# Fused attention and feed forward: the subtractions for the low parts of the probabilities and of v move from GpSimd to VectorE

## What was changed

The two functions of GpSimd that subtract are gone, and VectorE subtracts right behind its own rounding, under the same semaphores. GpSimd keeps the splits of weights and the stores of the output.

```diff
             def round_v(b, s):
...
                 nc.vector.tensor_copy(v_hi[i][:, :, cols], v_nat[i][:, :, cols]).then_inc(v_hi_ready, 1)
+                dve.wait_ge(v_hi_ready, n + 1)
+                nc.vector.tensor_sub(v_lo[i][:, :, cols], v_nat[i][:, :, cols],
+                                     v_hi[i][:, :, cols].bitcast(F32)).then_inc(v_ready, 1)
 
             def round_prob(b, s, u):
...
                 nc.vector.tensor_copy(prob_hi[u][:, :, :], prob[u][:, :, :]).then_inc(prob_hi_ready, 1)
+                dve.wait_ge(prob_hi_ready, n2 + 1)
+                nc.vector.tensor_sub(prob_lo[u][:, :, :], prob[u][:, :, :],
+                                     prob_hi[u][:, :, :].bitcast(F32)).then_inc(prob_lo_ready, 1)
...
         @block.gpsimd
-            def split_v(b, s):
-                i, n = s % 2, b * H + s
-                cols = v_cols(i)
-
-                pool.wait_ge(v_hi_ready, n + 1)
-                nc.gpsimd.tensor_tensor(v_lo[i][:, :, cols], v_nat[i][:, :, cols],
-                                        v_hi[i][:, :, cols].bitcast(F32), ALU.subtract).then_inc(v_ready, 1)
-
-            def low_prob(b, s, u):
-                n2 = 2 * (b * H + s) + u
-
-                pool.wait_ge(prob_hi_ready, n2 + 1)
-                nc.gpsimd.tensor_tensor(prob_lo[u][:, :, :], prob[u][:, :, :],
-                                        prob_hi[u][:, :, :].bitcast(F32), ALU.subtract).then_inc(prob_lo_ready, 1)
-
...
-                    split_v(b, s)
-                    if s == 0:
-                        gap(b, plan[s][0])
-                    low_prob(b, s, 0)
-                    if s:
-                        gap(b, plan[s][0])
-                    gap(b, plan[s][1])
-                    low_prob(b, s, 1)
-                    gap(b, plan[s][2])
+                    for items in plan[s]:
+                        gap(b, items)
```

## What the kernel has to compute

```python
# q, k, v: (4, 12, 448, 64); cap: scalar
scores = (1 / sqrt(64)) * q @ k.T
scores = cap * tanh(scores / cap)
attn = exp(scores - max(scores)); attn = attn / (sum(attn) + 1e-09)
x = (attn @ v) transposed and reshaped to (1792, 768)
# w_in: (768, 2048); w_out: (2048, 768)
h = x @ w_in
g = where(h > 0, h, exp(min(h, 0)) - 1)
out = g @ w_out
```

## The kernel as it stood

| | before |
|---|---|
| median of 3 runs | 771.23 us |
| the profiled execution's own time | 772.25 us |
| its span | 770.4 us |
| TensorE (PE) busy | 728.9 us, 95% |
| VectorE (DVE) busy | 518.2 us, 67% |
| ScalarE (ACT) busy | 355.6 us, 46% |
| GpSimd (POOL) busy | 267.8 us, 35% |
| granted TensorE clock, mean | 0.973 |
| PE busy, DVE busy, clock from 140 to 190 us | 42.5, 43.3 of 50 us, 0.93 |
| the same from 190 to 340 us | 145.0, 115.1 of 150 us, 0.99 |
| the same from 340 to 500 us | 156.7, 114.2 of 160 us, 0.98 |
| the same from 500 to 640 us | 140.0, 99.1 of 140 us, 1.00 |

### Its profile

The page is one execution under the profiler, slowest core; times in us unless marked ns, Lnnn a source line. Parts: engine busy times, 40 slices in busy tenths (PEclk is TensorE's granted clock), DMA queues, the critical chain, the costliest instruction groups (busy, mean ns, idle before and its releaser), DMA issues.

```text
span 770.4 us, 9432 instructions
## 1 busy us (share of the span) xinstructions
PE 728.9 (95%) x3546; PEld 642.4 (83%) x3546; DVE 518.2 (67%) x716; ACT 355.6 (46%) x478; POOL 267.8 (35%) x163
## 2 busy tenths in 40 slices
PE   7969897988899998999999998999999999999997
PEld 6545587877799988999999997999999998999996
DVE  4759887888876687888855475879875466554000
ACT  5959565555565535445645433554644541110000
POOL 2212165555775743333433341423343351000000
PEclk8989899999999999999999998999999999999999
DMA  5252447657476577556545436655655426667542
GB/s 121 54 159 60 95 163 237 205 186 229 145 265 221 204 252 215 164 171 221 190 144 182 156 106 180 198 182 187 205 166 164 158 94 201 229 216 272 206 179 71
DMA packets 118236, 135.88 MB, mean 176 GB/s; under 512 B 69328, under 2 KB 94352, under 8 KB 112048
## 3 DMA queue, kind: packets, MB, share of 16 engines
q1 hardware_dynamic: 117232, 131.16, 52.8%
q0 software_dynamic: 960, 4.13, 2.0%
HBM read 104.60 MB, written 30.67 MB: 176 GB/s over the span
## 4 chain that ended last, share of the span: by engine, by line
PE 81%; DVE 10%; DMA 5%; SPq 2%; issue 1%; ACT 1%; POOL 1%; DVEq 0%
PE acc_ps L378 19%; PE acc_ps L379 19%; PE acc_ps L380 19%; PE s_ps L337 4%; PE s_ps L338 4%; DMA qk_nat<-in_k 4%; PE o_ps L351 3%; PE o_ps L366 3%; PE o_ps L367 3%; PE o_ps L368 3%; DVE g_hi L666 3%; PE qk_ps L326 2%; PE yt_ps L416 1%; DVE q_los L588 1%; SPq L229 1%
## 5 line engine op out<-in xcount | busy, mean ns | idle before, releaser
L767 POOL TENSOR_TENSOR prob_lo<-prob,prob_hi 112x896 fp32r<-112x896 f32 x72 | 158.7, 2205 | 132.9 <-DVE prob_hi L603 132.9
L378 PE MATMUL acc_ps<-x_hi,w_pair 128*128 128x448 f32 x384 | 145.1, 378 | 14.9 <-DVE g_lo L668 12.2
L379 PE MATMUL acc_ps<-x_lo,w_pair 128*128 128x448 f32 x384 | 143.7, 374 | 0.0
L380 PE MATMUL acc_ps<-x_hi,w_pair 128*128 128x448 f32 x384 | 143.2, 373 | 0.0
L378 PE MATMUL acc_ps<-g_hi,w_pair 128*128 128x448 f32 x384 | 141.6, 369 | 0.0
L379 PE MATMUL acc_ps<-g_lo,w_pair 128*128 128x448 f32 x384 | 141.1, 368 | 0.0
L380 PE MATMUL acc_ps<-g_hi,w_pair 128*128 128x448 f32 x384 | 141.0, 367 | 0.0
L492 ACT ACTIVATE prob<-s_ps,tanh_scale 112x896 f32<-112x896 f32 x84 | 84.7, 1009 | 69.1 <-PE s_ps L338 67.9
L521 ACT ACTIVATE e_sb<-acc_ps 128x448 f32<-128x448 f32 x64 | 34.8, 544 | 150.6 <-PE acc_ps L380 150.4
L378 PEld LDWEIGHTS acc_ps<-x_hi,w_pair 128*128 128x128 f32 x384 | 74.6, 194 | 23.9 <-POOL w_pair L773 10.1
L495 ACT ACTIVATE prob<-prob,cap_sb 112x896 f32<-112x896 f32 x84 | 87.8, 1045 | 2.7
(11 more groups left out here) (56 smaller groups left out, 1058.5 us busy)
## 6 DMA issues: line engine op xcount, KB each, us to landing
w_pair<-w_split SPq DMA_DIRECT2D x48, 768.0 KB, 4.8
w_pair<-w_split SPq DMA_DIRECT2D x36, 1024.0 KB, 5.0
w_split<-w_pair SPq DMA_DIRECT2D x16, 768.0 KB, 5.4
w_split<-w_pair SPq DMA_DIRECT2D x12, 1024.0 KB, 6.5
w_raw<-in_moe_w_in SPq DMA_DIRECT2D x16, 384.0 KB, 3.8
w_raw<-in_moe_w_out SPq DMA_DIRECT2D x12, 512.0 KB, 4.4
qk_nat<-in_q SPq DMA_DIRECT2D x48, 112.0 KB, 4.8
qk_nat<-in_k SPq DMA_DIRECT2D x48, 112.0 KB, 4.8
```

The costliest lines, as they stand in the source:

```text
L378: nc.tensor.matmul(acc[:, 0:S], wh, rows_hi(a), start=first and a == 0, stop=False)
L379: nc.tensor.matmul(acc[:, 0:S], wh, rows_lo(a), start=False, stop=False)
L380: last = nc.tensor.matmul(acc[:, 0:S], wl, rows_hi(a), start=False, stop=final and a == blocks - 1)
L767: nc.gpsimd.tensor_tensor(prob_lo[u][:, :, :], prob[u][:, :, :], prob_hi[u][:, :, :].bitcast(F32), ALU.subtract).then_inc(prob_lo_ready, 1)
```

## On the chip

Faster: a run takes 2.5% less time than it did.

| | before | after |
|---|---|---|
| median | 771.31 us | 751.64 us (750.37 to 752.30) |
| ratio of the times | | 0.9748, 95% interval 0.9730 to 0.9767 |
| span of the profiled execution | 770.4 us | 750.0 us |
| PE busy | 728.9 us | 719.4 us |
| DVE busy | 518.2 us | 544.3 us |

The account below looks back on a forecast made before the run. TensorE was taken to set the end, so only its gaps could be won: 4 us of the 12.2, 3 to 4 us of the 13.3 and 2 us of the clock, giving 771 - 10 = 761 us, range 753 to 770.

Parts of the forecast that it names:

- Only TensorE's gaps can be won; 12.2 us for the low part of g, 13.3 us for q and k: TensorE is busy 145.0 of 150 us from 190 to 340 us; 4 and 3 to 4 us of these waits go.
- Two us of the clock: From 140 to 196 us, where TensorE's granted clock is 0.93, 2 us come back.
- The stretch from 140 to 196 us counts: Stalled roundings, then a weight split and its store behind a low part of the probabilities, hold TensorE there.
- For all stretched VectorE operations 50 to 60 us of the excess go, net some 45 us more work: On VectorE, without GpSimd's 72 long operations, 50 to 60 us of stretching go; its load rises some 45 us net.
- The rounding of 5.67 us: VectorE's rounding of g, 0.41 us undisturbed, was said to take 5.67 us where two GpSimd operations run beside it.
- An estimate of 90 + 13 us for the new subtractions: On VectorE, 72 subtractions of about 1.25 us and 36 of about 0.36 us add 103 us.
- Its store stands ahead of the loads of q and k: Between 140 and 196 us, a weight chunk's store goes ahead of loads TensorE waits for; 3 to 4 of 13.3 us won.
- After 340 us about 1 us can be won: In the part of the kernel after 340 us, the change gains only about 1 us.
- The rival, that VectorE's fixed order puts 1.25 us ahead of every activation: Subtractions ahead of the feed forward's activation in 36 heads, a sixth exposed, cost some 7 us: 778 us; chance of slower 0.11.

## Review

### Why the change was faster, and by more than forecast

The forecast was 761 us, in 753 to 770; measured were 751.6 us, 19.7 us under the kernel before instead of 10. The way it went was as forecast, the size was not. The step that failed most is the term for TensorE's clock, put at 2 us, which measured 9.5; the two waits were put at 7 to 8 us together and gave 13.2, of which other waits took back some 2.

**The main cause.** TensorE sets the end, and up to about 280 us it waited for VectorE, whose instructions stood still while GpSimd subtracted. With GpSimd's old order put back as waits only, and its subtractions left out, 12.4 us of the 19.7 stayed (ratio 0.9839). With idle subtractions of the same sizes put in at the same places, whose result nobody reads, the kernel took 784.6 us instead of 761.0, and TensorE's wait for the low part of g rose from 5.7 to 22.3 us. The other 7 us came from GpSimd's order being free. Part of that is the store of a batch's output, which left 2.9 us ahead of the load of q instead of 1.1: in the kernel before, that store issued earlier and nothing else took 765.5 us against 773.3, ratio 0.9889. But with the old order put back as waits and the store early, 757.3 us were measured, only 1.9 us of the 7 by the ratio (0.9814, interval 0.9785 to 0.9844, against 0.9839), and in the traces of both kernels with the old order the lead is 8.1 and 8.2 us at 274 us, where the full change has 12.6. So the larger part of the order seems to lie ahead of the turns, where TensorE waits 2.7 and 3.1 us for k and after the full change not at all; the exact division is open.

**"Only TensorE's gaps can be won; 12.2 us for the low part of g, 13.3 us for q and k."** The gaps were the right ones: the forecast took 4 us of the first and 3 to 4 us of the second, and both waits fell by 6.6 us. But the sentence left out a second source, nearly as large. Of 20.4 us of span, 10.9 were idle time, and 9.5 were busy time, because the granted clock is back at 1.00 from 140 us on, where it had been 0.93 from 140 to 190 us and 0.98 from 340 to 500 us.

**"Two us of the clock."** This term was mis-sized most: 9.5 us. The forecast priced the clock of one stretch, 140 to 196 us. In the kernel before, the granted clock was 0.50 in five stretches behind 100 us, at 122, 160, 180, 197 and 467 us, 20.5 us in all with TensorE busy for 18.9; by an estimate from these, half of the 18.9 us goes at the full clock, which is the 9.5 us. After the change there is no such stretch from 100 to 740 us. Each of the five came behind a wait of TensorE of 2.2 to 3.9 us, so a wait can be paid twice: at 465.5 us it waited 2.65 us, and then its matmuls came 0.37 us apart instead of 0.20, which made the stretch from 468.1 to 474.0 us 2.6 us longer than the same work took at the other turn; the 5.1 us won there are both together. It is not so behind every wait: at 291 us TensorE waited 2.1 us, its matmuls went on 0.20 us apart, and 2.3 us were won.

**"The stretch from 140 to 196 us counts."** It was a part of the place. Of the 13.7 us of lead made up to 274 us, some 5 were there at 143 us, ahead of that stretch, as the splits of weights and the stalls beside them begin near 100 us.

**"For all stretched VectorE operations 50 to 60 us of the excess go, net some 45 us more work."** The excess that went was 80 us (106.5 us of added work, 26.1 us more busy time). The roundings of g went from 60.1 to 26.9 us, those of x from 22.6 to 7.4, the minimum of the activation from 38.0 to 25.8, and two-input operations from one tile in SBUF to another shrank too. The mechanism was right. The rounding of 5.67 us had been read as standing beside two GpSimd operations. It was three in a row, the low part of a probability and two splits, and the rounding sat out all three. That was the exception: of 57 stretched instructions 49 sat out one GpSimd operation, and some got in between two that follow each other without a gap. Where short operations join longer ones to a run, it can still cost much: with v left on GpSimd the kernel took 762.3 us, and 44.9 of the 56.0 us by which VectorE's instructions were stretched there stood beside two or three GpSimd operations, up to 6.22 us for a subtraction of 1.09; with v alone moved nothing was won (ratio 1.0001).

The Trainium skill, page "SBUF — State Buffer", section "Who interferes with whom", says of GpSimd and a VectorE instruction in one of its 2-port modes, which a cast can be in, "Whoever issues first gets the shared pair for the whole instruction", and that the other one fully blocks. The traces agree that the block is full: a rounding that began 0.9 us after GpSimd's subtraction ended 0.26 us after GpSimd's work. They also show it over up to three GpSimd instructions (6.32 us), where the sentence speaks of one. Which mode these roundings were in, no run here shows.

**"An estimate of 90 + 13 us for the new subtractions."** Undisturbed they take 1.09 and 0.43 us, so 72 and 36 of them are 79 + 15 us. The estimate of 1.25 us scaled a 448-column row (625 ns) with no fixed part. The measured 106.5 us include some 12 us that were still stalled beside the splits, which the estimate left out; that 103 came out so near is luck.

**"Its store stands ahead of the loads of q and k."** This named the store of a weight chunk at 188 us, and its wait for k of 2.2 us is gone; with the old order put back as waits it is 2.7 us.

**"After 340 us about 1 us can be won."** This step failed. At the turn near 460 us alone 5.1 us were won. The forecast had looked at GpSimd only as a source of stalls and of splits, and not at the store of the output behind the last low part of a probability; the row of waits had said that q and k were waited for four times, and two of the four were at the turns.

**The rival, that VectorE's fixed order puts 1.25 us ahead of every activation.** It cost next to nothing: TensorE's wait for the low part of g fell, and the new wait for the low part of a probability is 1.1 us in all. VectorE was 83% busy from 190 to 340 us (42.4 + 81.8 of 150 us).

### What to carry to other kernels

Look for VectorE instructions far over their shortest time and line them up with GpSimd's: if they end together, VectorE spends GpSimd's time too, and moving the work may cost VectorE little (here 106 us of work for 26 us). Beside GpSimd's total look for its unbroken runs, because one short operation at the wrong place can lengthen a run that VectorE sits out, and so time the parts of such a move together and not only one by one. When an engine that also issues DMAs gets freed, see what its DMAs then overtake. Read the granted clock behind each wait of TensorE, and where it falls, price the slow matmuls with the wait.

### What was not expected of the hardware

- A VectorE rounding of 0.41 us, and a VectorE subtraction of two tiles of 1.09 us, took up to 5.67 and 6.22 us: both sat out three back-to-back GpSimd subtractions, not only the one that was running. Another rounding (4.01 us) got in after two of three, and 49 of the 57 stretched instructions of the kernel before sat out one; what decides is open.
- A subtraction of 896 columns over 112 partitions took 2.2 us on average on GpSimd and 1.09 us on VectorE undisturbed; on the spare tile, read twice and written in place, GpSimd took 2.74 us on average.
- One store of 1120 KB from GpSimd, issued 2.6 us ahead of a load of 112 KB from SyncE, went with a landing time of 9.10 us for that load; the median of those loads is 4.8 us. With the store issued earlier and nothing else changed, the kernel took 765.5 us instead of 773.3.
- Of two waits of TensorE, of 2.1 and 2.65 us, only behind the second was the granted clock at 0.50, for 6.8 us.
